# Attention with two gated convolutions: the first attention run spread over three engines, scores six steps ahead

**Trace summary.** One profiled execution on the slowest core, in us unless ns is written; L12 is line 12 of the kernel. 1 busy time (PEld: TensorE's weight loads), 2 busy tenths in 40 slices (PEclk: granted clock), 3 DMA queues, 4 the chain that ended last, 5 costly groups with the idle time before them and its releaser, 6 DMA issues.

```text
span 442.0 us, 10152 instructions
## 1 busy us (share of the span) xinstructions
PE 416.1 (94%) x3632; PEld 380.0 (86%) x3632; DVE 318.8 (72%) x1118; ACT 277.4 (63%) x906; POOL 88.9 (20%) x125
## 2 busy tenths in 40 slices
PE   3788999889999999999999999999999999999997
PEld 2455779778899988998889988998889989999997
DVE  6665897789994778378894868468895777547760
ACT  4696785586667754486775855387765864276132
POOL 2011339966001400041000500023000320014000
PEclk9999999999999999999999999999999999999999
DMA  8829120000122002300213002120221000000002
GB/s 261 287 77 319 48 92 7 1 1 13 66 72 88 0 1 74 108 19 0 74 49 114 1 1 73 42 86 1 73 49 56 14 0 1 26 31 0 2 15 93
DMA packets 24274, 25.84 MB, mean 58 GB/s; under 512 B 6048, under 2 KB 18336, under 8 KB 24224
## 3 DMA queue, kind: packets, MB, share of 16 engines
q1 hardware_dynamic: 24224, 25.20, 18.0%
HBM read 20.47 MB, written 4.72 MB: 57 GB/s over the span
## 4 chain that ended last, share of the span: by engine, by line
PE 76%; ACT 11%; POOL 5%; issue 2%; DVE 2%; DMA 1%; SPq 1%; ACTq 0%; DVEq 0%
PE bank L945 19%; PE bank L946 18%; PE bank L947 18%; PE bank L922 7%; PE bank L891 6%; PE bank L881 5%; POOL w_lo L416 4%; PE bank L993 3%; ACT conv L540 2%; ACT bank L531 2%; ACT conv L546 2%; DMA k_all<-k_t 1%; ACT g_hi L553 1%; ACT probs L470 1%; POOL g_lo L437 1%
## 5 line engine op out<-in xcount | busy, mean ns | idle before, releaser
L945 PE MATMUL bank<-g_hi,w_hi 128*128 128x288 f32 x384 | 116.2, 303 | 0.1
L946 PE MATMUL bank<-g_lo,w_hi 128*128 128x288 f32 x384 | 113.4, 295 | 0.0
L947 PE MATMUL bank<-g_hi,w_lo 128*128 128x288 f32 x384 | 113.2, 295 | 0.0
L437 POOL TENSOR_TENSOR g_lo<-conv,g_hi 128x288 fp32r<-128x288 f32 x64 | 52.8, 826 | 286.8 <-ACT g_hi L553 286.8
L741 DVE SCALAR_TENSOR_TENSOR conv<-bank,taps,conv 128x288 f32<-128x288 f32 (+1 forms) x128 | 65.7, 514 | 57.2 <-ACT conv L540 56.9
L945 PE MATMUL bank<-x_hi,w_hi 128*128 128x290 f32 (+1 forms) x352 | 104.3, 296 | 2.1 <-POOL w_lo L416 2.1
L946 PE MATMUL bank<-x_lo,w_hi 128*128 128x290 f32 (+1 forms) x352 | 104.2, 296 | 0.0
L947 PE MATMUL bank<-x_hi,w_lo 128*128 128x290 f32 (+1 forms) x352 | 103.9, 295 | 0.0
L945 PEld LDWEIGHTS bank<-g_hi,w_hi 128*128 128x128 f32 x384 | 72.3, 188 | 1.1 <-issue 0.5
L946 PEld LDWEIGHTS bank<-g_lo,w_hi 128*128 128x128 f32 x384 | 72.4, 188 | 0.0
L947 PEld LDWEIGHTS bank<-g_hi,w_lo 128*128 128x128 f32 x384 | 72.3, 188 | 0.0
(11 more groups left out here) (52 smaller groups left out, 566.2 us busy)
## 6 DMA issues: line engine op xcount, KB each, us to landing
w_raw<-panels SPq DMA_DIRECT2D x12, 512.0 KB, 6.6
y_t<-y_sb SPq DMA_DIRECT2D x32, 144.0 KB, 1.7
q_tile<-q_t SPq DMA_DIRECT2D x16, 256.0 KB, 3.0
k_all<-k_t SPq DMA_DIRECT2D x16, 256.0 KB, 3.9
v_tile<-v_tiles SPq DMA_DIRECT2D x16, 256.0 KB, 2.8
q_tile<-q_t SPq DMA_DIRECT2D x4, 128.0 KB, 2.9
k_all<-k_t SPq DMA_DIRECT2D x4, 128.0 KB, 3.3
v_tile<-v_tiles SPq DMA_DIRECT2D x4, 128.0 KB, 2.7
```

Of the source, the lines that this page charges most:

```text
L437: pool.tensor_tensor(g1_lo[:, m, :], conv[n % DEPTH][:, :], g1_hi[:, m, :], ALU.subtract).then_inc(g1_lo_done, 1)
L945: pe.matmul(out, w_hi[:, p, col:col + P], hi(k), start=start, stop=False)
L946: pe.matmul(out, w_hi[:, p, col:col + P], lo(k), start=False, stop=False)
L947: last = pe.matmul(out, w_lo[:, p, col:col + P], hi(k), start=False, stop=stop)
```

**Starting point.**

- time, median of 3 runs: 444.31 us (442.09 to 445.78)
- the profiled execution's own time: 443.83 us, span 442.0 us
- PE busy (weight loads): 416.1 us, 94% (380.0 us, 86%)
- DVE busy: 318.8 us, 72%
- ACT busy: 277.4 us, 63%
- POOL busy: 88.9 us, 20%
- PE busy from 0 to 10, 10 to 20, 20 to 30, 30 to 40 us: 10.00: 3.13, 8.80, 6.72, 8.10
- PE busy in 100 to 200, 200 to 300, 300 to 400 us: 98.70, 98.21, 98.21
- DVE busy in 50 to 60 us: 9.86
- chain that ended last, by engine: PE 76%, ACT 11%, POOL 5%, issue 2%, DVE 2%, DMA 1%

**Computes.**

```python
scores = scale * q @ k.T                            # per batch and head
scores = where(0 <= i - j < 128, scores - slope[h] * |i - j|, -1e9)
attn = exp(scores - rowmax(scores))
attn = attn / (sum(attn) + 1e-9)
x = attn @ v                                        # heads side by side: (4, 576, 512)

h = maximum(x @ w_in, 0)                            # (4, 576, 1024)
x = (h * sigmoid(conv3(h))) @ w_out                 # 3 taps per channel, centred
y = ((x @ w_val) * sigmoid(conv5(x))) @ w_out2      # 5 taps per channel, causal
```

**Modification.** In the lone run POOL, not DVE, multiplies the probabilities with the inverse sums, and the two middle copies of each turned step (64 partitions by 128) go from ACT to DVE, which starts them when ACT's copy is done. Scores are made six steps ahead of the turns (four before), with 7 probability buffers (6 before). The sums of two steps are guarded and inverted by one instruction each instead of two. The first turn of each run of slots is done at the close of the run before it, behind its last mixes. The queries and keys of tile 1 are loaded ahead of the first values and weights. POOL makes the low parts of w_in in pieces of 256 columns across its four panels, where it went panel by panel, and PE waits for them by the piece.

```diff
@@ -26,8 +26,9 @@
 
 
 
-LOOK = 4
-RING = LOOK + 2
+LOOK = 6
+RING = LOOK + 1
+SUMS = 4
 V_RING = 3
 
 T_RING = 4
@@ -233,6 +236,9 @@
         def width_of(t):
             return TAIL if t == FULL else P
 
+        def inverse_of(step, half):
+            return inverse[step // 2 % (SUMS)][:, step % 2, half:half + 1]
+
         def scores_at(step, half):
 
             return s_ps[half][:, 2 * P * (step % 2):2 * P * (step % 2) + SEEN]
@@ -283,6 +289,10 @@
         def first_of_run(g):
 
             return 2 * g % STEPS in (0, FIRST)
+
+        def turned_early(g):
+
+            return g > 0 and first_of_run(g)
 
         def slots_of(c):
 
@@ -367,9 +377,9 @@
                     store(*out_of(c, j))
 
             load_queries_and_keys(0)
+            load_queries_and_keys(1)
             load_values(0)
             load_panel(0)
-            load_queries_and_keys(1)
             load_values(1)
             sp.dma_start(taps1[:, :, :], taps1_in).then_inc(taps_loaded, 16)
             sp.dma_start(taps2[:, :, :], taps2_in).then_inc(taps_loaded, 16)
...
@@ -426,10 +436,13 @@
                 pool.tensor_tensor(x_lo[:, :, SEAM:PLAIN * P], x_raw[:, :, SEAM:PLAIN * P],
                                    x_hi[:, :, SEAM:PLAIN * P], ALU.subtract).then_inc(seam_split, 1)
 
-            def w_in_low(n):
-
-                pool.wait_ge(w_in_rounded, n + 1)
-                low_pieces(n, w_in_split)
+            def w_in_low(i):
+
+                at = PIECE * i
+                for n in range(P_OUT):
+                    pool.wait_ge(w_in_rounded, n + 1)
+                    pool.tensor_tensor(w_lo[:, n, at:at + PIECE], w_raw[:, n, at:at + PIECE],
+                                       w_hi[:, n, at:at + PIECE], ALU.subtract).then_inc(w_in_split, 1)
 
             def g1_low(c, m):
                 n = KW * c + m
@@ -437,8 +450,21 @@
                 pool.tensor_tensor(g1_lo[:, m, :], conv[n % DEPTH][:, :], g1_hi[:, m, :],
                                    ALU.subtract).then_inc(g1_lo_done, 1)
 
+            def divide(step):
+                if step >= FIRST:
+                    return
+                _, t, _ = where(step)
+                r = step % RING
+                pool.wait_ge(inverse_done, step // 2 + 1)
+                for half in halves_of(t):
+                    lo, hi = packed(t, half)
+                    last = pool.tensor_scalar(probs[r][:, lo:hi], probs[r][:, lo:hi],
+                                              inverse_of(step, half), None, ALU.mult)
+                last.then_inc(lone_normal, 1)
+
             def slot(g):
-                pass
+                divide(2 * g + 4)
+                divide(2 * g + 5)
 
             def close(g):
                 pass
@@ -450,13 +476,15 @@
                     g1_low(c, j - 2)
                 if c == 0 and j == KW + 2:
                     seam_low()
-                if c == 0 and DOWN0 <= j < DOWN0 + P_OUT:
+                if c == 0 and DOWN0 <= j < DOWN0 + PANEL // PIECE:
                     w_in_low(j - DOWN0)
                 if c == 0 and j in (DOWN0 + P_OUT, DOWN0 + P_OUT + 1):
                     split_panel(P_VAL + j - DOWN0 - P_OUT)
                 if c == 1 and j in (KW + 2, KW + 6):
                     split_panel(P_OUT2 + (j - KW) // 4)
 
+            for step in range(4):
+                divide(step)
             walk(slot, close, beat)
 
         @block.scalar
@@ -469,7 +497,7 @@
                     lo, hi = packed(t, half)
                     last = act.activation(probs[r][:, lo:hi], probs[r][:, lo:hi], ACT.Exp,
                                           bias=neg_max[r][:, half:half + 1], scale=-1.0,
-                                          accum_out=total[r][:, half:half + 1])
+                                          accum_out=total[step // 2 % (SUMS)][:, step % 2, half:half + 1])
                 last.then_inc(probs_done, 1)
 
             def exps_of(step):
@@ -477,7 +505,8 @@
                     exps(step)
 
             def slot(g):
-                turned_rows(2 * g)
+                if not turned_early(g):
+                    turned_rows(2 * g)
                 exps_of(2 * g + LOOK - 1)
                 turned_rows(2 * g + 1)
                 if g % 2 == 0 and not first_of_run(g):
@@ -493,14 +522,17 @@
 
                 to = probs_t[step % T_RING]
                 if 0 < t < FULL:
-                    act.copy(to[:, :].rearrange("p (a s) -> p a s", s=P)[:, 0:4:3, :],
-                             t_ps[:, 0:4 * P].rearrange("p (a s) -> p a s", s=P)[:, 0:3:2, :])
-                    act.copy(to[SUB:P, P:2 * P], t_ps[SUB:P, P:2 * P])
+                    last = act.copy(to[:, :].rearrange("p (a s) -> p a s", s=P)[:, 0:4:3, :],
+                                    t_ps[:, 0:4 * P].rearrange("p (a s) -> p a s", s=P)[:, 0:3:2, :])
                 elif t == 0:
-                    act.copy(to[:, 3 * P:4 * P], t_ps[:, 2 * P:3 * P])
+                    last = act.copy(to[:, 3 * P:4 * P], t_ps[:, 2 * P:3 * P])
                 else:
-                    act.copy(to[:, 0:P], t_ps[:, 0:P])
-                act.copy(to[0:SUB, 2 * P:3 * P], t_ps[0:SUB, P:2 * P]).then_inc(copied, 1)
+                    last = act.copy(to[:, 0:P], t_ps[:, 0:P])
+                if step >= FIRST:
+                    if 0 < t < FULL:
+                        act.copy(to[SUB:P, P:2 * P], t_ps[SUB:P, P:2 * P])
+                    last = act.copy(to[0:SUB, 2 * P:3 * P], t_ps[0:SUB, P:2 * P])
+                last.then_inc(copied, 1)
 
             def tile_rows(tile):
                 b, t = tile // TILES, tile % TILES
@@ -514,6 +546,8 @@
 
             def close(g):
                 tile_rows(g // 2)
+                if 2 * g + 2 < ALL_STEPS:
+                    turned_rows(2 * g + 2)
 
             def seam_high():
                 act.wait_ge(up_done, KW)
...
@@ -660,33 +695,27 @@
                 if half == halves_of(t)[-1]:
                     ins.then_inc(scores_kept, 1)
 
-            def guard(step):
-                if step is None or step >= ALL_STEPS:
-                    return
-                r, n = step % RING, len(halves_of(where(step)[1]))
-                dve.wait_ge(probs_done, step + 1)
-                dve.tensor_scalar(guarded[r][:, 0:n], total[r][:, 0:n], 1e-9, None,
+            def guard(g):
+                r, n = g % (SUMS), len(halves_of(where(2 * g)[1]))
+                dve.wait_ge(probs_done, 2 * g + 2)
+                dve.tensor_scalar(guarded[r][:, :, 0:n], total[r][:, :, 0:n], 1e-9, None,
                                   ALU.add).then_inc(total_guarded, 1)
 
-            def invert(step):
-                if step is None or step >= ALL_STEPS:
-                    return
-                r, n = step % RING, len(halves_of(where(step)[1]))
-                dve.wait_ge(total_guarded, step + 1)
-                dve.reciprocal(inverse[r][:, 0:n], guarded[r][:, 0:n]).then_inc(inverse_done, 1)
+            def invert(g):
+                r, n = g % (SUMS), len(halves_of(where(2 * g)[1]))
+                dve.wait_ge(total_guarded, g + 1)
+                dve.reciprocal(inverse[r][:, :, 0:n], guarded[r][:, :, 0:n]).then_inc(inverse_done, 1)
 
             def normalise(step, half):
-                if step is None or step >= ALL_STEPS:
-                    return
                 _, t, _ = where(step)
                 r = step % RING
                 if half not in halves_of(t):
                     return
                 if half == 0:
-                    dve.wait_ge(inverse_done, step + 1)
+                    dve.wait_ge(inverse_done, step // 2 + 1)
                 lo, hi = packed(t, half)
                 ins = dve.tensor_scalar(probs[r][:, lo:hi], probs[r][:, lo:hi],
-                                        inverse[r][:, half:half + 1], None, ALU.mult)
+                                        inverse_of(step, half), None, ALU.mult)
                 if half == halves_of(t)[-1]:
                     ins.then_inc(probs_normal, 1)
 
@@ -694,11 +723,25 @@
                 scores(step, 0)
                 scores(step, 1)
 
+            def invert_both(g):
+                if 2 * g < ALL_STEPS:
+                    guard(g)
+                    invert(g)
+
             def divide(step):
-                guard(step)
-                invert(step)
-                normalise(step, 0)
-                normalise(step, 1)
+                if FIRST <= step < ALL_STEPS:
+                    normalise(step, 0)
+                    normalise(step, 1)
+
+            def middle_rows(step):
+
+                _, t, _ = where(step)
+                dve.wait_ge(copied, step + 1)
+                to = probs_t[step % T_RING]
+                reach(dve, mixed, step - T_RING + 1)
+                if t > 0:
+                    dve.tensor_copy(to[SUB:P, P:2 * P], t_ps[SUB:P, P:2 * P])
+                dve.tensor_copy(to[0:SUB, 2 * P:3 * P], t_ps[0:SUB, P:2 * P]).then_inc(middle_copied, 1)
 
             def low_of_panel(i):
 
```

(52 more changed lines are left out.)

**Predicted.** Bounds: TensorE and ScalarE sharing one score bank in the lone attention run, and a second stretch with the w_in and turned-block waits. 444.3 - 0.5 + 0.5 - 0.4 - 1 - 1.5 - 1 - 0.5 = about 440.5 us, range 436.5 to 444.5.

**After the run.** The kernel now needs 2.2% more time.

| | before | after |
|---|---|---|
| time, median | 443.46 us (442.09 to 445.78, 4 runs) | 454.52 us (452.72 to 455.15, 4 runs) |
| ratio after to before | | 1.0221, 95% interval 1.0176 to 1.0265 |
| span of the profiled execution | 442.0 us | 453.4 us |
| first product of the convolutions starts at | 35.10 us | 43.83 us |
| PE busy (weight loads) | 416.1 (380.0) us | 421.2 (383.9) us |

The change makes the kernel 2.2% slower, where 440.5 us (436.5 to 444.5) was predicted. Times in this document are medians of all executions, a few of which fell in a slower state; the ratios and their intervals leave those out.

A forecast was written before the change was run, and what follows sets the result against it.

The forecast's parts named there:

- the paired sums: VectorE, first chunk: pairing the sums spares two small instructions a slot, a gain of about 0.5 us.
- GpSimd's divisions: Lone run: no term of their own; only if late for the first turns were they part of the feared loss.
- The look ahead: Start of the lone run: 1.56 us more scores before the first turn, counted as a net loss of 0.5 us.
- the stretch that the prediction took as full and untouched: Between 100 and 400 us, where TensorE was said to be busy over 98% of the time.
- my term for the earlier key load: Lone run: the earlier load takes away at most 0.47 us of wait, entered as a gain of 0.4 us.
- The copies on VectorE: Lone run: two copies at 0.2 us each, gap near 1.0 us, six slots gain only about 0.5 us.
- the strongest way to the other side: Each slot: VectorE copies behind four score reductions, GpSimd's divisions late for first turns; 0.7 us a slot, 445 us total.
- The early first turns: Heads of runs: 1.5 us gained at the second stretch's wait on turned blocks, about 1 us over later runs.
- the one of 1.8 us that I had singled out: Second stretch: TensorE's wait on turned blocks after GpSimd's panels and g_lo, which the early first turn was to remove.
- The w_in pieces: Second stretch: the second chunk's first product starts without its 2.1 us wait, 1 us of it counted as kept.
- This given-back gain: Second stretch: GpSimd's pieces still take 11.15 us and its chain goes on, so only 1 of 2.1 us stays.
- The sum: Whole kernel: all terms taken from 444.3 us, stated as about 440.5 us.

**Why the prediction was wrong.**

**The main cause, which it did not have: two orderings of queues that the longer look ahead and the moved copies made wrong.** In SyncE's queue the loads of the keys stand behind a load of values that waits: with the keys issued first, the changed kernel took 446.65 instead of 454.5 us, 7.9 us less. In VectorE's queue copies that TensorE waits for stand behind divisions that are needed later: with the copies moved ahead as well it took 442.55 us, another 4.1 us less. The rest comes from the kernel before: scores six steps ahead, with the keys issued first, cost 3.2 us there (447.2 against 444.0 us), and the early first turns alone gave 5.0 us (439.2 against 444.3 us). With 444.0 us for the kernel before, the median over the later comparisons, 444.0 - 5.0 + 3.2 + 4.1 + 7.9 is 454.2 us, where 454.5 us was measured; the kernel before with the first two would be at 442.2 us, and the changed one without the last two is at 442.55 us. By the ratios to the kernel before on the same chip the two sides lie 0.5% apart, about 2 us, so they meet no closer than the intervals allow. The sum counts the order of the w_in pieces, the paired sums and GpSimd's divisions as nothing. The paired sums have not been run alone, nor the early turns together with the longer look ahead and nothing else.

**The look ahead.** The prediction said that six steps ahead only puts one more group of scores before the first turn and costs 0.5 us net. That step failed. It asked what the scores wait for on TensorE and VectorE, and not when their inputs are issued. SyncE takes its instructions in order; the load of values for tile n + 1 waits for mixes that free its buffer, and the loads of the queries and keys for tile n + 2 came behind it. With four steps ahead the first scores of a tile came a slot later than now, which covered the load; with six TensorE waited for keys nine times, 11.7 us in all, 4.9 of them at the start, where no order helps. Seven of these waits lie behind 120 us, in the stretch that the prediction took as full and untouched. On the kernel before with nothing else changed, six steps ahead took 461.7 us, and 447.2 us when SyncE issued the queries and keys first. The order of loads is worth more there, 14.5 against 7.9 us; one reason is that in the changed kernel the key load at the end of the lone run was hidden in part behind the late copy.

The trace shows the order: in the changed kernel the load of the values was issued at 32.58 us, when the mix before it had ended at 32.56 us, and the queries and keys at 32.95 and 33.54 us, one behind the other. The Trainium skill, page "DMA: Bandwidth & Descriptors", section "Anatomy of one DMA — SWDGE (gpsimd) path", says that a DMA's wait for a semaphore happens on the sequencer that issues it, before dispatch. The trace agrees, though the section is on DMAs that GpSimd issues and these are SyncE's.

The 3.2 us that remain are the late start, the term I had as 0.5 us. The first turn comes at 11.3 instead of 8.7 us: I counted the 1.56 us of the extra group of scores, and not that the group has to wait before it can start, 1.73 us for the keys of tile 1 on the kernel before, 1.37 us for VectorE in the changed kernel. I also counted on getting this time back later, and the lone run gave nothing back: the first product of the convolutions was 3.05 us late. The same place held my term for the earlier key load, 0.4 us: the wait of 0.47 us for the keys of tile 1 is gone in the changed kernel, and that for VectorE stands there.

**The copies on VectorE.** The prediction gave them 0.2 us each and a gap of 1.0 us behind a turn; they take 0.29 and 0.28 us, and the gap is 1.18 us, a little longer than the 1.09 us with ScalarE. This step failed too: the 0.5 us of gain was none. Both engines copy one behind the other from the same bank, so moving the work shortened no chain. It named, as the strongest way to the other side, copies that fall behind VectorE's score reductions, at 0.7 us a slot. The kind was right, the place not: in the changed kernel the reductions were in time, and it was the divisions for the next run, in the last two of six slots, that put one copy off by 1.7 us. With the copies ahead of them the kernel with well-ordered loads took 442.55 us, as with all copies on ScalarE (442.7 us). On the kernel before, with its four steps ahead and VectorE still dividing, the moved copies alone cost 3.1 us (447.1 us), and there four score reductions did stand in front of copies once, in a gap of 1.68 us.

**What a wait of 2.8 us costs.** I had priced waits by their own length. Behind the wait of 2.84 us TensorE's granted clock was 0.50 from 36 to 40 us, and 1.00 where the wait had been cut to 1.36 us. From the turn ahead of the wait to the first product of the convolutions this made 3.7 us, of which the wait itself is 1.5 us. How long the wait is does not decide it alone: behind one of 1.68 us, with the moved copies on the kernel before, the clock was 0.53 from 28 to 31 us, and behind the 2.1 us wait for the low parts of w_in it was 1.00 in the kernel before and 0.66 from 77 to 82 us with the early first turns.

**GpSimd's divisions.** The prediction counted them as free unless they came late, and alone they were: 444.0 us, no difference, although each takes 0.76 us where VectorE takes 0.27 us. They are not free in every order: in the changed kernel set back to four steps ahead, with its sums inverted in pairs, TensorE waited 10.8 us for them (447.9 us). With the middle copies on VectorE and the late loads, giving the divisions back to VectorE made the kernel slower, 460.2 us, as VectorE then had too much.

**The early first turns.** I gave them 2.5 us; alone on the kernel before they gave 5.0 us, and the same with the w_in pieces or with GpSimd's divisions was 3.8 and 2.8 us faster than before. The mechanism was right, its size and place were not: the waits at the heads of the runs from 62 us on, 6.7 us, fell to 2.4 us, but the one of 1.8 us that I had singled out stayed. There ScalarE's copies of the early turn (at 100.88 us) stand in its queue behind a cast (at 100.54 us) of g_hi, the rounded part of the gated values, which waits for VectorE's gates, so the second turn of that head waits as the first did.

**The w_in pieces.** I counted 1 of 2.1 us as kept. Next to the early first turns the pieces brought nothing (440.5 against 439.2 us, with ranges that overlap): the 2.1 us wait went, and one of 2.8 us for the convolution came 8 products later. In the chain of waits GpSimd's pieces and further panels run on to 87.5 us in both orders, and the subtraction of g_lo and the convolution come behind them. This given-back gain I had foreseen, at half its size.

**The sum.** Its terms add up to 439.9 us, not to the 440.5 us that it states; next to a miss of 14 us that changes nothing.

**What stays open.** The size of the paired sums by themselves; why the changed kernel with the copies moved ahead of the divisions, but the loads left late, had a median of 457.7 us when its profiled execution was at 453.4 us; what the look ahead of six could give if the extra scores were not made before the first turn; and why the granted clock fell behind some waits of about 2 us and not behind others.

**What to carry to other kernels.**

When a stage is made to run further ahead, move everything that feeds it ahead as well: look in the queue that issues its loads for what stands in front of them and what that waits for. An operation that another engine waits for goes first in its engine's queue, before work that is only needed a slot later, and this is checked slot by slot, above all where a phase ends and the work changes. Before moving work off a busy engine, see whether the chain through it gets shorter or only changes its name.

**What the hardware showed that I had not expected.**

VectorE's division of a 128x192 float32 block in SBUF took 0.27 us with GpSimd idle (0.55 us for two). In the changed kernel, with GpSimd subtracting w_lo, four took 2.77 us, 0.69 us each, about the pace of the four subtractions beside them, 0.71 us each. Score reductions, which read PSUM, kept their 0.35 us beside a cast on GpSimd (at 106.30 us), and 0.34 us beside such a subtraction (at 97.22 us with the early first turns alone). Timelines of VectorE and of GpSimd in the changed kernel:

```profile
106.30 0.35 DVE L691 CUSTOM_DVE_ANT_0 probs<-bank,bias 128x192 f32<-128x192 f32 x1
...
107.40 2.77 DVE L717 TENSOR_SCALAR probs<-probs,inverse 128x192 f32<-128x192 f32 x4
```

```profile
107.21 2.85 POOL L426 TENSOR_TENSOR w_lo<-w_raw,w_hi 128x256 fp32r<-128x256 f32 x4
```

The Trainium skill, page "GPSIMD Engine Reference", section "1. Specifications", says that GpSimd shares its SBUF interfaces with VectorE, with contention for some of VectorE's instructions. These lengths fit that, but no run here took GpSimd's work away at this place to show it.

The moment at which TensorE gets to its faster pace at the start is not fixed by the program. Turns of three blocks take 0.87 to 0.90 us at the early pace and 0.52 to 0.55 us later, although the granted clock reads 1.00 in all these stretches. The changed kernel with the keys issued first, and the same with the copies moved ahead in slots 4 and 5, are one program up to about 30 us; the first still had a turn of 0.88 us at 21.15 us, the second one of 0.52 us at 20.65 us, and by slot 4 it was 1.85 us ahead. The profiled execution with the early turns and GpSimd's divisions still had a turn of 0.88 us at 28.59 us; it took 444.8 us, the longest of seven.

So single executions of one program can differ by 2 us before the changed instructions are reached, and a part worth 1 to 2 us is not told apart by a few runs.
